# Fused attention and two feed-forward layers: an earlier k maximum for the two units of a last slot, and a new order of other first steps

## The diff under test

Steps 0 and 1 of VectorE are ordered anew, and step 2 of ScalarE. A unit that begins in the last slot of a tile (`at_end`: units 8 and 12) takes the maximum of k along the free axis at the end of the slot before, and makes it whole across partitions at the end of its first slot rather than of its second. For all units, the half maximum of q and (of the others) the maximum of k now stand before the late copy and the last low part of the next tile's input. In step 2, ScalarE takes k's exponential first and then moves the half sums of q, for all twelve units.

```diff
+        def at_end(u):
+            return UNIT_AT[u] % FB == FB - 1
...
   ScalarE
                         if step == 2:
+                            k_exp(u)
                             q2_sum_move(u)
-                            k_exp(u)
...
   VectorE, behind the slot's softplus or elu
                     for u, step in working(n):
                         if step == 4 and f > 0:
                             x_copy(u)
+                    for u, step in working(n):
+                        if step == 0:
+                            q2_half_max(u)
+                            if not at_end(u):
+                                k_maximum(u)
                     if f == FB - 1 and last:
                         if UNIT_AT[last] + 4 == n + 1:
                             x_copy(last)
                         split_low(g + 1, KB - 1)
                     for u, step in working(n):
-                        if step == 0:
-                            q2_half_max(u)
+                        if step == (0 if at_end(u) else 1):
+                            k_maximum_whole(u)
+                    for u, step in working(n + 1):
+                        if step == 0 and at_end(u):
                             k_maximum(u)
-                        if step == 1:
-                            k_maximum_whole(u)
```

## The program it belongs to

```
attention (B=4, H=8, S=576, D=64):
    q_s = softmax of q over D;  k_s = softmax of k over S (max over S is subtracted, divisor has + 1e-9)
    kv  = k_s^T @ v             (64x64 for each batch and head)
    x   = q_s @ kv              -> 2304 x 512
layer 1:  h = x @ w_in  (512 -> 2048);   g = softplus(h);   y = g @ w_out  (2048 -> 512)
layer 2:  h = y @ w_in2 (512 -> 2048);   g = elu(h);        out = g @ w_out2 (2048 -> 512)
```

## Baseline

| what | value |
| --- | --- |
| median of 3 runs | 849.57 us (849.23 to 850.83) |
| profiled execution, its own time | 851.86 us |
| its span | 850.3 us |
| PE (TensorE matmul) busy | 838.2 us, 99% |
| PEld (TensorE weight load) busy | 715.8 us, 84% |
| DVE (VectorE) busy | 356.9 us, 42% |
| ACT (ScalarE) busy | 350.9 us, 41% |
| POOL (GpSimd) busy | 307.2 us, 36% |
| mean granted TensorE clock | 0.998 of full |
| chain of work that ended last | PE 95%, DVE 2%, ACT 1% |

### Profiler output for the unedited kernel

How to read it: one execution, slowest core, us unless ns; L and a number is a source line. 1 busy time by engine, 2 the same in 40 slices (tenths; PEclk the granted TensorE clock), 3 DMA queues, 4 the chain that set the end, 5 groups by cost and what they waited for, 6 DMA issues and landing times.

```text
span 850.3 us, 11297 instructions
## 1 busy us (share of the span) xinstructions
PE 838.2 (99%) x4346; PEld 715.8 (84%) x4346; DVE 356.9 (42%) x703; ACT 350.9 (41%) x692; POOL 307.2 (36%) x270
## 2 busy tenths in 40 slices
PE   8999999999999999999999999999999999999998
PEld 6787777778778789999998888888888888999997
DVE  5476675566765553233224222422242224223222
ACT  4866653554644444344666222322232223223221
POOL 4887722233223322223888322222222222222221
PEclk9999999999999999999999999999999999999999
DMA  9893202221022200002432000100010001001001
GB/s 184 232 254 62 42 2 42 42 43 30 16 40 42 42 1 1 1 1 70 128 115 84 0 1 1 50 0 1 1 49 1 1 1 49 1 1 38 1 1 37
DMA packets 83061, 36.38 MB, mean 43 GB/s; under 512 B 72384, under 2 KB 72640, under 8 KB 83008
## 3 DMA queue, kind: packets, MB, share of 16 engines
q1 hardware_dynamic: 81744, 35.25, 16.7%
q10 hardware_dynamic: 1264, 0.41, 0.2%
HBM read 30.93 MB, written 4.72 MB: 42 GB/s over the span
## 4 chain that ended last, share of the span: by engine, by line
PE 95%; DVE 2%; ACT 1%; issue 1%; DMA 1%; SPq 0%; ACTq 0%; DVEq 0%
PE h L1014 29%; PE y L1032 16%; PE y L1049 15%; PE h L1019 14%; PE y L1053 8%; PE y L1036 7%; PE u L964 1%; PE u L981 1%; PE h L999 1%; PE u L999 1%; DMA early<-in_q_dram 1%; PE y L973 0%; PE y L964 0%; PE h L924 0%; DVE xy L811 0%
## 5 line engine op out<-in xcount | busy, mean ns | idle before, releaser
L445 POOL TENSOR_TENSOR g_lo<-fold,g_hi 128x512 fp32r<-128x512 f32 (+1 forms) x159 | 188.0, 1182 | 482.9 <-DVE fold L839 283.0
L1014 PE MATMUL h<-x_hi,w_hi 128*128 128x512 f32 (+1 forms) x464 | 170.5, 367 | 0.3 <-ACT x_hi L552 0.3
L1014 PE MATMUL h<-x_hi,w_lo 128*128 128x512 f32 (+1 forms) x464 | 170.6, 368 | 0.0
L836 DVE SCALAR_TENSOR_TENSOR g_hi<-fold,h 128x512 fp32r<-128x512 f32 (+1 forms) x80 | 50.8, 634 | 267.7 <-PE y L1053 233.6
L579 ACT ACTIVATE fold<-h 128x512 f32<-128x512 f32 (+1 forms) x80 | 44.4, 555 | 260.7 <-PE h L1019 260.7
L826 DVE SCALAR_TENSOR_TENSOR g_hi<-h,fold 128x512 fp32r<-128x512 f32 (+1 forms) x78 | 49.5, 635 | 158.3 <-PE y L1036 130.6
L1019 PE MATMUL h<-x_lo,w_hi 128*128 128x512 f32 (+1 forms) x464 | 113.7, 366 | 0.0
L1014 PEld LDWEIGHTS h<-x_hi,w_hi 128*128 128x128 f32 x464 | 87.1, 188 | 12.7 <-ACT x_hi L552 0.7
L1014 PEld LDWEIGHTS h<-x_hi,w_lo 128*128 128x128 f32 x464 | 87.1, 188 | 11.5
L1019 PEld LDWEIGHTS h<-x_lo,w_hi 128*128 128x128 f32 x464 | 85.0, 188 | 10.6
L569 ACT ACTIVATE fold<-h 128x512 f32<-128x512 f32 (+1 forms) x78 | 43.1, 553 | 120.6 <-PE h L1019 119.7
(11 more groups left out here) (141 smaller groups left out, 1233.0 us busy)
## 6 DMA issues: line engine op xcount, KB each, us to landing
w_raw<-in_moe_w_in_dram SPq DMA_DIRECT2D x24, 256.0 KB, 4.2
w_raw<-in_moe_w_out_dram SPq DMA_DIRECT2D x24, 256.0 KB, 4.3
out_dram<-ubuf SPq DMA_DIRECT2D x17, 256.0 KB, 2.5
ubuf<-in_k_dram SPq DMA_DIRECT2D x20, 144.0 KB, 3.0
ubuf<-in_q_dram SPq DMA_DIRECT2D x40, 72.0 KB, 2.5
ubuf<-in_v_dram SPq DMA_DIRECT2D x20, 144.0 KB, 3.2
early<-in_moe_w_in_dram SPq DMA_DIRECT2D x8, 256.0 KB, 4.4
early<-in_moe_w_out_dram SPq DMA_DIRECT2D x8, 256.0 KB, 4.6
```

Of the source, the lines that this page charges most:

```text
L445: nc.gpsimd.tensor_tensor(g_lo[:, n % 2, 0:t], fold[:, n % 2, 0:t], g_hi[:, n % 2, 0:t].bitcast(F32), ALU.subtract).then_inc(glo_done, 1)
L836: nc.vector.scalar_tensor_tensor(out=g_hi[:, n % 2, 0:t], in0=a, scalar=-1.0, in1=h, op0=ALU.add, op1=ALU.max).then_inc(ghi_done, 1)
L1014: nc.tensor.matmul(hidden_bank(n)[:, 0:t], w(f // 4, kk)[:, f_cols(f)], x_hi[:, kk, 0:t], start=(kk == 0 and w is w_in_hi), stop=False)
```

## Expected

TensorE, 99% busy, was taken as the bound: 1.47 + 0.95 us of waits + 1.6 for the clock, less about 0.1, is 3.9 us off 849.57, so 845.7 us; 8 times in 10 between 844.9 and 847.4.

## Timing with the edit

The edit hardly moved the run time (-0.43%).

| kernel | median us | runs | lowest to highest |
| --- | --- | --- | --- |
| before | 849.58 | 5 | 849.23 to 851.34 |
| with the change | 846.56 | 5 | 846.34 to 847.05 |

The change made the kernel 3.02 us faster. The recorded ratio is 0.9957, with a 95% interval of 0.9944 to 0.9969; that of the two medians is 0.9964, inside the interval. The profiled execution after took 847.05 us, its span is 845.5 us, and its mean granted clock is 0.999.

The account below looks back on a forecast made before the run.

Parts of the forecast that it names:

- TensorE's waits for the exponential: Before the kv products of units 8 and 12: waits of 1.65 and 1.12 us shrink, winning 1.47 and 0.95 us.
- fall of the clock: Behind unit 8's wait, TensorE's clock falls to 0.69 and 0.50 in two 2 us stretches; avoiding it wins 1.6 us.
- Both halves are needed: ScalarE's move of q's sums alone would take 0.9 us ahead of k's exponential, so VectorE's and ScalarE's edits go together.
- The rest of the wait: At units 8 and 12, some 0.18 and about 0.17 us of TensorE's waits for the exponential stay.
- side case: If the clock falls as before for a short wait too, or fell in few timed runs: 847.3 us; no own chance.
- The strongest way to the other side: k's maximum delays unit 7's late copy; next tile's first hidden block waits over 1 us, clock falls: about 850.5 us.
- 0.1 was allowed for: Work now put before unit 7's late copy was to cost about 0.1 us of the gain.

## Looking back

### Why the prediction was right, and which term was mis-sized

The forecast was 845.7 us, with 844.9 to 847.4 as the range; the kernel took 846.56 us. The direction and the mechanism hold: TensorE's waits for the exponential went away. The term that was mis-sized is the clock's: 1.6 us of the forecast gain was for a fall of the clock that the median run of before doesn't have. The waits alone, 2.63 us, give the measured time.

**The cause of the gain.** TensorE was 99% busy before, and the change took away two of its few stops: 1.65 us ahead of the kv product of unit 8 and 1.12 us ahead of that of unit 12, both spent waiting for ScalarE's exponential of k. In the trace after, about 0.04 us of each is left. Less 0.06 us for a longer wait at the end of the first tile, this is 1.61 + 1.08 - 0.06 = 2.63 us off the 849.27 us that the kernel before takes in its runs with a full clock (mean granted clock over 0.998), or 846.64 us; the two timings of the whole change gave 846.56 and 846.78 us.

**The same sum holds for five kernels, and for the sixth within 0.4 us.** The waits of TensorE in the stretch of the change, read from each trace, and the times; the old kernel has 0.27 + 1.65 + 1.12 = 3.04 us of them:

| kernel | waits: end of tile 0, unit 8, unit 12 | sum us | 849.27 less the waits won | measured us |
| --- | --- | --- | --- | --- |
| whole change | 0.33, 0.04, 0.04 | 0.41 | 846.64 | 846.56, 846.78 |
| early maximum, old order on ScalarE | 0.35, 1.08, 1.08 | 2.51 | 848.74 | 848.64 |
| early maximum for unit 8 only | 0.34, 0.04, 1.01, and 0.16 at the end of tile 1 | 1.55 | 847.78 | 847.87 |
| early maximum for unit 12 only | 1.49, 1.05, 0.04 | 2.58 | 848.81 | 848.71 |
| old kernel, unit 8's wait filled with matmuls | 0.27, 1.65 (1.36 of it filled), 1.13 | 3.05 | 849.28 | 849.20 |
| old kernel with the new order on ScalarE | 0.26, 1.65, 1.13 | 3.04 | 849.27 | 850.10; 849.63 in its seven runs with a full clock |

**Both halves are needed: shown.** The prediction said that the move of q's sums would take 0.9 us ahead of the exponential. With ScalarE's order alone both waits stayed, at 1.65 and 1.13 us, since VectorE's subtraction was late. With VectorE's part alone both were 1.08 us, since the 0.89 us of copies stood ahead. The exponential starts when the later of two things is done, VectorE's subtraction and what ScalarE has ahead of it, and each half of the change moves one of them.

**The rest of the wait: 0.04 us, where 0.18 was expected for the first and 0.17 for the second.** I had the exponential start where the softplus ended in the trace before, at 131.10 us. In the trace after, where this stretch runs 0.5 us earlier, it starts at 130.51 us, 0.10 us ahead of the recorded end of the step before it (129.97 + 0.64 = 130.61), and that overlap is most of the difference. The subtraction, forecast to end near 130.8 us, ended at 129.68; of these 1.1 us the same 0.5 us is the earlier stretch. The rest brought nothing, because the softplus was the later of the two.

**The clock: the failed term.** I read a fall to 0.69 and 0.50 behind unit 8's wait in the one profiled execution, priced it at 1.6 us, and took that off a median. The price is nearly right. A third stretch, at 0.96, makes it 1.7 us by the trace (busy times by stretch, before):
```profile
138.00:140.00 2.00, 2.00 (x10) 1.60 (x9) 0.89 (x2) 0.00 (x0) 0.00 (x0) 0.96 0.67 108
```
By the runs it is 1.5 us: over 50 runs of the kernel before, ten had a mean clock of 0.998 or less and a median of 850.81 us, against 849.27 us of the other forty. But only one run in five is so, and the median does not hold the fall. The direct test: with the wait of unit 8 filled by six matmuls, which leave its end where it was, the clock stayed at 1.00 in the profile, none of 11 runs had a mean clock of 0.998 or less, and the kernel took 849.20 us, as before. What the change wins there is the rarer long run: none of its 10 runs had such a clock. The prediction had this as a side case, for which it gave 847.3 us: the forecast gain of 3.9 us less 1.6. Most of what then still differs from 846.56 us is the leftover of the waits (0.08 us in place of 0.35) and the start, 849.57 us in place of the 849.27 us of runs with a full clock. Both lie on the side opposite to the clock's 1.6 us, so the forecast came within 0.9 us in part by luck.

**When the clock fell.** In the two profiled executions that show it, the fall of the clock followed a wait of 1.65 us of TensorE with 24 small matmuls (0.92 us) behind it. In one of the two, that of the new order on ScalarE alone, it fell a second time, near 22 us: behind a wait of 1.58 us and 24 small matmuls of the same shape, in a part that all kernels share. In the other seven profiles the wait there was 0.55 to 1.07 us, and the clock held. So not every run with a lowered mean clock need have its fall at unit 8. That unit 8's wait brings most of them is shown by the other kernels. In those where TensorE stood idle for 1.49 us or less at a time in the stretch of the change (the whole change, VectorE's half, the early maximum for either unit alone, and the filled wait) none of 55 runs had a mean clock of 0.998 or less. In the two with 1.65 us 15 of 62 had. Whether the small matmuls behind the wait count in it, no run separates. The Trainium skill, "TensorE: Matmul & The Clock Gate", section "What's actually happening", says that the default state is throttled and activity releases it, and that at its start the same kernel shows a different count of slow matmuls from run to run. The runs agree with the second in that the clock differs between runs of one kernel, here in its midst: 10 of 50 have a lowered mean clock and 40 don't. The throttled default no profile here shows: the granted clock reads 1.00 for the first matmuls, behind a wait of 1.98 us.

**The strongest way to the other side** was that the k maximum of 1.5 us, ahead of unit 7's last steps, would delay the late copy by over 1 us. Part of it came: counted from VectorE's work on the hidden block a slot earlier, unit 7's turned q (the transpose of q) came 0.7 us later than before (104.41 to 115.25 us, where it was 104.99 to 115.10). But there was room for it. VectorE's late copy began at 119.83 us and ScalarE's at 119.76, both 0.9 us behind the start of TensorE's product for them, as before, and the wait at the end of tile 0 grew by 0.06 us only, where 0.1 was allowed for. The 850.5 us named for this case has no sum behind it: 1.5 us lost against 2.42 us of waits won would still be 848.65 us. But the danger is real in this place. With the early maximum for unit 12 alone, unit 8's k maximum ran right ahead of that copy, and the wait was 1.49 us. The early slot is needed not only for the kv product but also because the other steps of the slot were put ahead of the copy.

**The profile overstates the gain.** The spans differ by 850.3 - 845.5 = 4.8 us: 2.6 for the waits, 1.6 for the clock in the run that happened to be profiled, and 0.6 by which the run was ahead before the first early maximum (a copy of VectorE at 106.43 us before and 105.86 us after). These 0.6 us are there before any changed instruction runs: TensorE begins 24 small matmuls of the attention ahead of the tiles at 22.24 us before and at 21.63 us after. And two profiled executions of the changed kernel differ by as much (spans of 845.5 and 844.9 us).

**Not settled:** with ScalarE's order alone, the seven runs with a full clock had a median of 849.63 us, 0.4 over the kernel before, and 5 of 12 runs showed the slow clock, where the kernel before had 10 of 50. The waits of TensorE in the stretch of the change are the same in the trace, and its second fall of the clock, near 22 us, lies where nothing was changed; the interval of the ratio includes 1, and no run was made to tell noise from an effect.

### What to carry to other kernels

When one engine is 99% busy, add up its idle rows one by one: here three rows with 3.0 us of waits, and what each variant made of them, gave the times of five kernels within 0.15 us, and of a sixth within 0.4 us in its runs with a full clock. A consumer that waits for the later of two producers gains little from an earlier one alone (here nothing and 0.6 us, of 2.6 us for both), so move both, and look at what the moved work now stands ahead of. Before a fall of the clock seen in a profiled execution is counted as gain, look whether the median runs have it: read the profiled execution's own time and mean clock beside them.

### What the runs showed of the hardware

The granted clock of TensorE went from its full level (2.4 GHz) to half (PEclk 0.50, 1.2 GHz) behind a wait of only 1.65 us, and in one profile also behind one of 1.58 us, each with 24 small matmuls next. It doesn't do so each time: 10 of 50 runs of one kernel with the 1.65 us wait have a lowered mean clock. The lowered stretch cost 1.5 us per run where it came (850.81 against 849.27 us). With six matmuls of no use in that wait, 1.52 us of work, none of 11 runs had it. With waits of at most 1.49 us in its place none of 44 further runs had it.
